# Routing between attention and experts: early gates ahead, slot and line maps shared with ScalarE, fewer identity turns

**Profile.** One profiled execution on the slowest core, in us unless ns is written; L12 is line 12 of the kernel. 1 busy time (PEld: TensorE's weight loads), 2 busy tenths in 40 slices (PEclk: granted clock), 3 DMA queues, 4 the chain that ended last, 5 costly groups with the idle time before them and its releaser, 6 DMA issues. The chain is left out here.

```text
span 1128.8 us, 22085 instructions
## 1 busy us (share of the span) xinstructions
PE 1100.4 (97%) x7392; PEld 974.9 (86%) x7393; DVE 771.0 (68%) x1411; ACT 599.7 (53%) x1415; POOL 368.5 (33%) x367
## 2 busy tenths in 40 slices
PE   7999999999879999999999999999999999999997
PEld 6666667666569999999999899999999999999997
DVE  6788888888876655655566885575579674674762
ACT  5878878787535555555565752342345343441431
POOL 8987888878530111011104203010013002000002
PEclk9999999999999999999999999999999999999999
DMA  4366645644237884788577341331331434331312
GB/s 127 105 182 176 196 140 155 173 137 108 69 99 200 224 211 145 201 214 217 143 198 202 92 140 57 102 109 45 111 112 36 119 100 153 105 106 45 112 41 98
DMA packets 207780, 149.66 MB, mean 133 GB/s; under 512 B 12446, under 2 KB 203550, under 8 KB 207718
## 3 DMA queue, kind: packets, MB, share of 16 engines
q1 hardware_dynamic: 203446, 133.79, 43.1%
q0 software_dynamic: 3568, 14.82, 4.4%
q10 hardware_dynamic: 704, 0.23, 0.1%
HBM read 128.29 MB, written 20.53 MB: 132 GB/s over the span
## 5 line engine op out<-in xcount | busy, mean ns | idle before, releaser
L2074 PE MATMUL qb<-BH,l_WH 128*128 128x448 f32 x504 | 185.4, 368 | 0.6 <-DVE quads L1883 0.6
L2075 PE MATMUL qb<-BL,l_WH 128*128 128x448 f32 x504 | 185.2, 368 | 0.0
L2076 PE MATMUL qb<-BH,l_WL 128*128 128x448 f32 x504 | 185.2, 368 | 0.0
L1779 ACT ACTIVATE l_WH<-stream 128x384 fp32r<-128x384 f32 x209 | 100.6, 515 | 127.3 <-PE ob L2097 102.4
L2015 POOL TENSOR_TENSOR quads<-quads 128x448 f32<-128x448 f32 x24 | 30.7, 1277 | 381.1 <-DVE quads L1883 381.1
L1883 DVE TENSOR_TENSOR quads<-qb,quads 128x448 f32<-128x448 f32 x168 | 100.2, 620 | 67.0 <-PE qb L2076 66.8
L1879 DVE TENSOR_TENSOR l_WL<-stream,l_WH 128x384 fp32r<-128x384 f32 x209 | 121.7, 600 | 20.3 <-ACT l_WH L1779 20.3
L827 ACT ACTIVATE PR<-sc,negmax 112x448 f32<-112x448 f32 x192 | 121.1, 645 | 15.3 <-DVE negmax L545 14.1
L1615 PE MATMUL yb<-HH,W2H 128*128 128x256 f32 (+1 forms) x384 | 112.9, 294 | 0.5 <-DVE W2L L1557 0.5
L2095 PE MATMUL ob<-l_WH,GH 128*128 128x384 f32 x336 | 112.5, 335 | 0.4 <-DVE Y L1963 0.4
L2097 PE MATMUL ob<-l_WH,GL 128*128 128x384 f32 x336 | 112.3, 334 | 0.0
(11 more groups left out here) (261 smaller groups left out, 2536.1 us busy)
## 6 DMA issues: line engine op xcount, KB each, us to landing
raw<-in_moe_w_dram SPq DMA_DIRECT2D x68, 384.0 KB, 5.4
stream<-in_moe_w_dram SPq DMA_DIRECT2D x48, 512.0 KB, 5.6
stream<-w_sums SPq DMA_DIRECT2D x92, 192.0 KB, 2.5
w_sums<-Sb SPq DMA_DIRECT2D x12, 768.0 KB, 6.4
stream<-in_moe_w_out_dram SPq DMA_DIRECT2D x48, 192.0 KB, 2.4
stream<-in_moe_w_val_dram SPq DMA_DIRECT2D x36, 192.0 KB, 2.7
stream<-in_moe_w_gate_dram SPq DMA_DIRECT2D x33, 192.0 KB, 2.6
raw<-in_q_dram SPq DMA_DIRECT2D x24, 224.0 KB, 3.4
```

What stands on the lines that cost most here:

```text
L2074: nc.tensor.matmul(bank, wh, bh, start=(k == 0), stop=False)
L2075: nc.tensor.matmul(bank, wh, bl, start=False, stop=False)
L2076: mm = nc.tensor.matmul(bank, wl, bh, start=False, stop=(k == 2))
```

**Old kernel.**

| what | before |
|---|---|
| median of 3 runs | 1133.05 us |
| the profiled execution's own time | 1130.32 us |
| its span in the profile | 1128.8 us |
| TensorE matmul busy | 1100.4 us, 97% of the span |
| VectorE, ScalarE, GpSimd busy | 771.0, 599.7, 368.5 us |
| TensorE matmul busy from 305 to 310 / 310 to 316 / 316 to 320 / 320 to 325 us | 2.83 / 3.93 / 3.64 / 2.79 us |
| granted TensorE clock from 290 to 325 us / from 325 to 335 us | 1.00 / 0.83 of full speed |
| gate stores on SyncE's queue, median from issue to landing | 3.1 us |
| gathers of the first job, median from issue to landing | 4.7 us |

**Reference program.**

```python
def reference(q, k, v, g_q, g_k, moe, moe2):                # all float32
    x = attention(rmsnorm(q, g_q), rmsnorm(k, g_k), v)      # 4 x 12 heads, 448 tokens, head size 64
    x = x.transpose(0, 2, 1, 3).reshape(1792, 768)
    xn = x / (norm(x) + 1e-6)                               # per token
    en = expert_emb / (norm(expert_emb) + 1e-6)
    logits = xn @ en.T / tau                                # 8 experts
    best = argmax(logits)
    gate = exp(logits - max)[best] / (sum(exp(logits - max)) + 1e-9)
    out[tokens of e] = gate * (relu(x @ w1[e]) @ w2[e])     # w1 768 x 1024, w2 1024 x 768
    y = sigmoid(out @ w_gate) * (out @ w_val) @ w_out       # 768 x 1536, 1536 x 768
```

**Modification.** GpSimd takes the power for the early norms before its maps, multiplies the logits by them and leaves four of the maps `HI` of early columns to ScalarE (two of these were VectorE's). ScalarE makes such a map in two steps, a Square of the distance and a Relu of one minus it; it also makes `LO` of six early and two late columns that way. The early exponential, sum, reciprocal and the three early gate stores stand before the late columns' work; the fourth store goes from ScalarE's queue to SyncE's. A partial sum of late logits is taken earlier. Twelve identity turns before the late part of the index map are left out, and four between the gathers' turns. Three small operations of the job lists move behind the index. The third gather's scaling is split between VectorE and ScalarE, and the table of slots is stored only after the third gather has landed.

```diff
-DVE_SLOTS = (6, 7)
-POOL_SLOTS = (0, 1, 2, 3, 4, 5, 8, 9, 10, 11)
+DVE_LINES, DVE_LATE = 6, 2
+ACT_LINES = EARLY - DVE_LINES + NT - DVE_LATE
+POOL_SLOTS = (0, 1, 2, 3, 4, 5, 8, 9)
+ACT_SLOTS = (6, 7, 10, 11)
...
             sp.wait_ge(r.gated_e, 1)
             for b in range(B - 1):
                 write_gate(nc.sync, b)
+            sp.wait_ge(r.gated, 1)
+            write_gate(nc.sync, B - 1)
...
+            early_e, L = [P, EARLY, E], r.L[:, 0:EARLY, :]
+
+            def shift_early():
+
+                pool.wait_ge(r.picked_e, 1)
+                chain(nc.gpsimd.tensor_tensor(L, r.LG[:, 0:EARLY, :], r.mx[:, 0:EARLY].unsqueeze(2).to_broadcast(early_e),
+                                              ALU.subtract))
...
                 pool.wait_ge(r.ranked_e, 1)
             first_constants(nc, c, r, pool)
             first_rms(0)
             first_rms(1)
-            pipeline(step, -2, PAIRS, pool, {-2: emb_norm, 1: lambda: constants(nc, c, r, pool), 21: logits_early})
+            pipeline(step, -2, PAIRS, pool, {-2: emb_norm, 1: lambda: constants(nc, c, r, pool), 21: logits_early,
+                                            22: shift_early})
+            pool.wait_ge(r.ssq_e, 1)
+            chain(nc.gpsimd.tensor_tensor(r.norm[:, 0:EARLY], r.ssq[:, 0:EARLY], r.half[:, 0:EARLY], ALU.pow))
+            nc.gpsimd.tensor_scalar(r.norm[:, 0:EARLY], r.norm[:, 0:EARLY], 1e-6, None, ALU.add).then_inc(r.norm_e, 1)
             early_slots(POOL_SLOTS[0:EARLY // 2])
             x_squares(0, PAIRS - 2)
-            pool.wait_ge(r.ssq_e, 1)
-            early_e = [P, EARLY, E]
-            chain(nc.gpsimd.tensor_tensor(r.norm[:, 0:EARLY], r.ssq[:, 0:EARLY], r.half[:, 0:EARLY], ALU.pow))
-            nc.gpsimd.tensor_scalar(r.norm[:, 0:EARLY], r.norm[:, 0:EARLY], 1e-6, None, ALU.add).then_inc(r.norm_e, 1)
-            L, EX, gsum = r.L[:, 0:EARLY, :], r.EX[:, 0:EARLY, :], r.gsum[:, 0:EARLY]
-            chain(nc.gpsimd.tensor_tensor(L, r.LG[:, 0:EARLY, :], r.mx[:, 0:EARLY].unsqueeze(2).to_broadcast(early_e),
-                                          ALU.subtract))
-            early_slots(POOL_SLOTS[EARLY // 2:])
+            EX, gsum = r.EX[:, 0:EARLY, :], r.gsum[:, 0:EARLY]
             pool.wait_ge(r.over_norm_e, 1)
             nc.gpsimd.tensor_tensor(L, L, r.norm[:, 0:EARLY].unsqueeze(2).to_broadcast(early_e),
                                     ALU.mult).then_inc(r.exp_in_e, 1)
-            pool.wait_ge(r.ssq_l, 1)
-            nc.gpsimd.tensor_tensor(r.norm[:, EARLY:], r.ssq[:, EARLY:], r.half[:, EARLY:], ALU.pow).then_inc(r.norm_pow, 1)
+            early_slots(POOL_SLOTS[EARLY // 2:])
             pool.wait_ge(r.exp_out_e, 1)
             chain(nc.gpsimd.tensor_tensor(EX[:, :, 0:4], EX[:, :, 0:4], EX[:, :, 4:8], ALU.add))
             chain(nc.gpsimd.tensor_tensor(EX[:, :, 0:2], EX[:, :, 0:2], EX[:, :, 2:4], ALU.add))
             chain(nc.gpsimd.tensor_tensor(gsum, EX[:, :, 0], EX[:, :, 1], ALU.add))
             nc.gpsimd.tensor_scalar(gsum, gsum, 1e-9, None, ALU.add).then_inc(r.gsum_e, 1)
+            pool.wait_ge(r.ssq_l, 1)
+            nc.gpsimd.tensor_tensor(r.norm[:, EARLY:], r.ssq[:, EARLY:], r.half[:, EARLY:], ALU.pow).then_inc(r.norm_pow, 1)
...
+                dve.wait_ge(pair_sum, EARLY // NT * KD)
+                nc.vector.tensor_reduce(r.ssq[:, early].rearrange("p (b t) -> p b t", t=NT),
+                                        QP[:, 0:(B - 1) * KD, :].rearrange("p (b k) t -> p b t k", k=KD),
+                                        AX.X, ALU.add).then_inc(r.ssq_e, 1)
+                dve.wait_ge(routed_out, PAIRS - 2)
+                only(nc.vector.tensor_reduce(LP[:, HEADS, :], LP[:, HEADS - NH:HEADS - 4, :].rearrange("p k x -> p x k"),
+                                             AX.X, ALU.add))
                 dve.wait_ge(r.counted_e, 1)
                 numbers(early, r.OHE, r.mask_e, r.incl_e, r.place_e, r.cap, tqk[:, 0:E * EARLY],
                         tqk[:, E * EARLY:2 * E * EARLY])
 
             def early_lines():
 
-                dve.wait_ge(pair_sum, EARLY // NT * KD)
-                nc.vector.tensor_reduce(r.ssq[:, early].rearrange("p (b t) -> p b t", t=NT),
-                                        QP[:, 0:(B - 1) * KD, :].rearrange("p (b k) t -> p b t k", k=KD),
-                                        AX.X, ALU.add).then_inc(r.ssq_e, 1)
+                dve.wait_ge(r.norm_e, 1)
+                nc.vector.reciprocal(r.norm[:, early], r.norm[:, early]).then_inc(r.over_norm_e, 1)
                 dve.wait_ge(r.ranked_e, 1)
-                for i in range(EARLY):
+                for i in range(DVE_LINES):
                     line_of(i).then_inc(r.lo_e, 1)
...
-                dve.wait_ge(routed_out, PAIRS - 1)
-                chain(nc.vector.tensor_reduce(LP[:, HEADS, :], LP[:, HEADS - NH:HEADS - 2, :].rearrange("p k x -> p x k"),
-                                              AX.X, ALU.add))
+                pair_squares(0, PAIRS - 2)
                 x_rows_out(0, PAIRS - 1)
                 logits(0, PAIRS - 1)
                 dve.wait_ge(routed_out, PAIRS)
                 chain(nc.vector.tensor_reduce(r.LG[:, late, :].rearrange("p t e -> p (t e)"),
-                                              LP[:, HEADS - 2:HEADS + 1, :].rearrange("p k x -> p x k"), AX.X, ALU.add))
+                                              LP[:, HEADS - 4:HEADS + 1, :].rearrange("p k x -> p x k"), AX.X, ALU.add))
                 best(late, r.OHL).then_inc(r.picked_l, 1)
-                pair_squares(0, PAIRS - 2)
+                dve.wait_ge(r.gsum_e, 1)
+                nc.vector.reciprocal(r.gate[:, early], r.gsum[:, early]).then_inc(r.gated_e, 1)
                 dve.wait_ge(r.last_sq, NT)
                 dve.wait_ge(pair_sum, PAIRS - 1)
                 nc.vector.tensor_reduce(r.ssq[:, late], QP[:, (B - 1) * KD:PAIRS, :].rearrange("p k t -> p t k"),
                                         AX.X, ALU.add).then_inc(r.ssq_l, 1)
-                dve.wait_ge(r.norm_e, 1)
-                nc.vector.reciprocal(r.norm[:, early], r.norm[:, early]).then_inc(r.over_norm_e, 1)
                 over_e = [P, NT, E]
                 only(nc.vector.tensor_tensor(r.L[:, late, :], r.LG[:, late, :],
                                              r.mx[:, late].unsqueeze(2).to_broadcast(over_e), ALU.subtract))
-                for i in DVE_SLOTS:
-                    chunk_of(i).then_inc(r.hi_e[1], 1)
                 dve.wait_ge(r.counted_l, 1)
                 numbers(late, r.OHL, r.mask_l, r.incl_l, r.place_l, r.carry, sc[1][:, 0, 0:E * NT],
...
                 chain(nc.vector.tensor_scalar(r.gsum[:, late], r.gsum[:, late], 1e-9, None, ALU.add))
                 nc.vector.reciprocal(r.gate[:, late], r.gsum[:, late]).then_inc(r.gated, 1)
-                dve.wait_ge(r.gsum_e, 1)
-                nc.vector.reciprocal(r.gate[:, early], r.gsum[:, early]).then_inc(r.gated_e, 1)
-                for i in range(EARLY + 1, TILES):
+                chunk_of(EARLY + 1).then_inc(r.hi_l, 1)
+                line_of(EARLY + 1).then_inc(r.lo_l, 1)
+                for i in range(EARLY + DVE_LATE, TILES):
                     chunk_of(i).then_inc(r.hi_l, 1)
-                    line_of(i).then_inc(r.lo_l, 1)
                 chain(nc.vector.tensor_tensor(c.cnt[:, :], r.incl_e[0:1, :, EARLY - 1], r.incl_l[0:1, :, NT - 1], ALU.add))
                 job_lists(nc, c, only, chain)
...
             pipeline(step, -1, PAIRS, act)
-            for f in range(2):
+            act.wait_ge(r.consts, CONSTS)
+            act.wait_ge(r.ranked_e, 1)
+
+            def lines_of(tiles, done):
+
+                for k, i in enumerate(tiles):
+                    nc.scalar.activation(r.apart[:, done + k, :], r.lines[:, :], ACT.Square,
+                                         bias=r.b[:, i:i + 1], scale=-1.0).then_inc(r.apart_sq, 1)
+                for k, i in enumerate(tiles):
+                    act.wait_ge(r.apart_sq, done + k + 1)
+                    nc.scalar.activation(r.LO[:, i, :], r.apart[:, done + k, :], ACT.Relu, bias=r.token[:, i:i + 1],
+                                         scale=r.minus_token[:, i:i + 1]).then_inc(r.lo_act, 1)
+
+            lines_of(range(DVE_LINES, EARLY), 0)
+            out_T(0, PAIRS - 1)
+
+            def slots_of(tiles, done):
+
+                for k, i in enumerate(tiles):
+                    nc.scalar.activation(r.off[:, done + k, :], r.slots[:, :], ACT.Square, bias=r.a[:, i:i + 1],
+                                         scale=-1.0).then_inc(r.off_sq, 1)
+                for k, i in enumerate(tiles):
+                    act.wait_ge(r.off_sq, done + k + 1)
+                    nc.scalar.activation(r.HI[:, i, :], r.off[:, done + k, :], ACT.Relu, bias=1.0,
+                                         scale=-1.0).then_inc(r.hi_e[1], 1)
+
+            def w1_high(f):
+
                 act.wait_ge(c.raw1_in[f], 16)
                 for ks in halves(KD):
```

(57 more changed lines are left out.)

**Outcome.** New time over old: 0.9946, so faster.

| | before | after |
|---|---|---|
| median | 1133.05 us (1131.16 to 1135.38, 5 runs) | 1127.77 us (1126.04 to 1129.88, 5 runs) |
| after / before | | 0.9946, 95% interval 0.993 to 0.9962 |
| the traced execution's own time | 1130.32 us | 1129.88 us |

The change takes 5.3 us off the medians; by the ratio it is 6.1 us, by its interval 4.3 to 7.9 us. So whole traces can't be subtracted here. What can be compared is one stretch at a time, counted from an event that the change doesn't touch: the start of the early columns' count on TensorE, 293.54 us before and 294.43 us after.

What follows compares the result with a forecast made beforehand. TensorE bounds the kernel, but a serial chain bounds the stretch from attention's end to the experts' first matmul. 4 + 0.4 = 4.4 us, less about 0.2, gives 1128.8 us, 8 times in 10 between 1126.4 and 1131.8 us.

Steps and rivals of the forecast that it cites:

- The gate stores hold the gathers, not the index: Routing to experts: gathers start over 3 us after the index because the last gate store lands some 3.1 us after issue.
- The last pair is multiplied about 1.5 us sooner, the late ranks about 2 us: Routing on VectorE: six maps on ScalarE and an earlier sum give 1.5 us; moving two slot maps brings late ranks 2 us.
- The first gather starts near 313.8 us, 4 us sooner: Start of the experts' gathers: with only the late store left, the first starts at about 313.8 us, 4 us earlier.
- the index 2.8 us sooner: End of VectorE's routing work: the index is ready near 311.7 us instead of 314.47.
- the late store still hold the gather: Before the first gather: only the late gate store is left, issued near 309.8 us and landed near 313.
- The twelve dropped identity turns lie in a wait and give nothing: TensorE before the late part of the index map: dropping twelve identity turns in a wait gains nothing.
- a fall of the clock: Strongest rival: earlier clock fall and delays from ScalarE's maps eat the gain, near 1136.6 us; slower by over 0.3%: 0.05.
- Half a scaling and two identity turns save 0.4 us: Experts' head, behind the gathers: half a scaling and two identity turns fewer save 0.4 us.
- The sum, 4.4 us less 0.2: Whole kernel: 4 us at the gather plus 0.4 us, less about 0.2 us for what turns into other waits.

**Why the prediction was right, and where one step missed.**

The main cause of the 5.3 us (6.1 us by the ratio) is that the gathers of the experts' first job start 4.5 to 4.75 us sooner. Two links of the routing do that: the stores of the early gates stand ahead of the late one, and VectorE is freed of eight line maps, so that the late index comes sooner. With both put back alone the kernel took 0.9987 of the time before (0.9976 to 0.9998) in place of 0.9946 (0.993 to 0.9962): 0.41 of the 0.54 per cent were gone, about three quarters by the points, and the first matmul came 33.89 us from the count, against 35.49 and 33.85 in two traces of the kernel before and 30.49 after. That kernel has the late gate store on SyncE's queue behind which the early ones wait, four stores there in place of three, so up to 0.7 us of its 4.7 us may be the edit's own. ("From the count" means, as above, from the start of the early columns' count on TensorE, which the change doesn't touch: 293.54 us before, 294.43 after.)

- "The gate stores hold the gathers, not the index." Right. In the kernel before the first gather started 3.3 and 3.1 us after the index (two traces), and in the four traces with the early stores ahead of the late one (the changed kernel, and it with the line maps on VectorE, with the twelve turns, or with the old head) 1.50 or 1.51 us. With only the early stores put behind the late one it was 3.39 us again, and the time 2.0 us longer by the points, within overlapping intervals. Of these 1.88 us more only half is the landing: the experts' part starts only after SyncE has issued its last store, so it started 0.92 us later, and the gather came 0.97 us later still behind that start. In the kernel before it was the landing alone: the experts' part started right behind VectorE's last operation (0.31 us), and the gather came 2.7 and 2.5 us behind that start, after the change 0.96. These stores carry 1.8 KB each and took 2.1 to 3.3 us from issue to landing in the traces of before and after, so what counts here is when the last of them is issued; issuing four in a row took 2.57 us. The Trainium skill, DMA: Bandwidth & Descriptors, section "Anatomy of one DMA — SWDGE (gpsimd) path", says that a DMA has a fixed cost of about 2 us, most of it the confirmation that the last byte has landed; the landings here agree, though these stores come from another engine's queue than the one that the section describes.
- "The last pair is multiplied about 1.5 us sooner, the late ranks about 2 us." Right: 1.54 us, and 2.07 us at the late lines' numbers (their operation ended 17.11 us from the count before and 15.04 after). With all line maps back on VectorE the last pair was 1.63 us later and the index 1.87 us.
- "The first gather starts near 313.8 us, 4 us sooner." It started at 313.88 us. But this traced execution was 0.9 us late at the count, so the gain was 4.5 to 4.75 us: the term was sized 0.5 to 0.75 us too small. The forecast put the index 2.8 us sooner and it came 2.99 us sooner; and it let the late store still hold the gather, 2.1 us behind the index, where it came 1.5 us behind it and the store had slack.
- "The twelve dropped identity turns lie in a wait and give nothing." This step missed. They lay in a wait, but TensorE's clock hung on them: without them it was at 0.50 of full speed (1.2 GHz) from 313 to 319 us, the 36 identity turns at the experts' start took 7.08 us in place of 4.12, and the turn of the token table behind them and VectorE's scaling behind it, not the gathers, held the first matmul. With the twelve turns put back alone the clock stayed at 1.00 and the first matmul came 1.14 us sooner; the ratio of the times was the same 0.9946, so that cost is shown in the trace and not in the time. It also hides other costs: with the early stores late, or with all line maps on VectorE, the gather was 1.9 us later and the first matmul only 0.6 us, while both together made it 3.4 us later. The forecast had named a fall of the clock as its strongest rival. The fall came, about 15 us earlier than it lay before, and did not eat the gain: before, the clock was at 0.51 from 328 to 331 us, under the first matmuls of the experts, and after it was at 1.00 there. The Trainium skill, TensorE: Matmul & The Clock Gate, section "What's actually happening", says that the half rate is the default and that activity of TensorE releases it; the traces with and without the turns agree.
- "Half a scaling and two identity turns save 0.4 us." With the experts' head alone as before (four identity turns ahead of each gather's turns, the third gather scaled by VectorE alone, the table of slots stored at once) the way from the first gather to the first matmul was 0.41 us longer; the time was 1.6 us longer by the points, within the intervals' overlap.
- The sum, 4.4 us less 0.2, stands against 3.4 to 5.0 us at the first matmul and 5.3 us in the medians (4.3 to 7.9 by the interval). Whole traces show less: from the count to the end 834.0 us after, 835.3 and 837.1 before. The traced execution of the changed kernel is the slowest of its five, and the traces don't show where the others won the rest. So the number came out near in part by luck: a gain at the gather was sized too small, and a cost of the clock was put at nothing.

Not settled is whether the change does anything to the start of attention. Both traces of before, and the one with only the line maps back, have the clock at 1.00 from 20 to 30 us; the other five traces of the changed kernel and its variants have it between 0.66 and 0.83 there, and come to the count at 294.4 to 295.1 us in place of 293.5 to 293.8. The kernel with only the line maps back differs from the changed one by nothing that runs there, so it may be chance; if it isn't, it takes back up to 1.5 us.

**What to carry to other kernels.**

Where a gather waits for an index and for small stores into the same rows, look at which of the two comes last: the gap from the index to the gather is the test, and a store that can be made early should not queue behind one that can't. Small stores issued last can also hold back the start of the next part. Moving work to an idle engine pays where it stood right ahead of the last serial chain. Two such links added up at the gather here, yet either one put back alone hardly moved the first matmul, so undo them together as well as one by one before you price them. Idle-time turns on TensorE that seem to lie in a wait may be what keeps its clock up for the next block: take them out one group at a time, with the granted clock of the stretch behind them in view.

**What the hardware showed unexpectedly.**

- The clock fell to 1.2 GHz at the turn from the routing to the experts though TensorE had stood still for no more than about 1.1 us at a time there: it was busy 1.65 of 3 us from 310 to 313 us, and 3.89 of the 5 us before. With twelve turns more (1.90 of 3 and 4.86 of 5 us) it did not fall.
- The three gathers of the first job were issued by GpSimd in 0.93 to 1.29 us each, but for one of 1.50 us (early stores and line maps both back) and one of 2.20 us, the second gather in the first trace of the kernel before; of the 1.64 us by which the first matmul came later in that trace than in the other one of the same kernel, 1.43 lie behind the first gather.
- In rows of equal operations ScalarE's two-step line maps took 0.30 us (Square, six in 1.77 us) and 0.39 us (Relu, six in 2.32 us) per map on 112x112, VectorE's one-step map 0.34 us in the kernel before (twelve in 4.08 us), 0.35 us with all twelve back on VectorE (4.21 us) and 0.43 us in the changed kernel (six in 2.60 us). Why VectorE's map took longer beside ScalarE's was not looked into.
